# Token mixing: angles three tiles and turns four tiles ahead, issued behind each step's token products

**Profiler page.** How to read it: one execution, slowest core, us unless ns; L and a number is a source line. 1 busy time by engine, 2 the same in 40 slices (tenths; PEclk the granted TensorE clock), 3 DMA queues, 4 the chain that set the end, 5 groups by cost and what they waited for, 6 DMA issues and landing times.

```text
span 656.3 us, 14120 instructions
## 1 busy us (share of the span) xinstructions
PE 642.2 (98%) x4016; PEld 549.2 (84%) x4016; DVE 417.7 (64%) x1008; ACT 295.7 (45%) x777; POOL 251.9 (38%) x322
## 2 busy tenths in 40 slices
PE   7999999999899999999999999999999999999995
PEld 5777777777688888888888888899999999999993
DVE  4887877878765365544646357869757557458450
ACT  6877877777443232232242323443344244243231
POOL 4745655555032212231131311356445445445420
PEclk9999999999999999999999999999999999999998
DMA  7667567675321136213522246330520220120011
GB/s 241 215 210 248 193 219 242 190 241 189 114 64 34 36 93 192 64 32 96 168 56 64 80 134 205 113 113 1 192 97 33 65 96 33 64 96 32 17 48 53
DMA packets 61337, 76.71 MB, mean 117 GB/s; under 512 B 4208, under 2 KB 41328, under 8 KB 61296
## 3 DMA queue, kind: packets, MB, share of 16 engines
q1 hardware_dynamic: 61296, 76.24, 36.1%
HBM read 51.06 MB, written 25.17 MB: 116 GB/s over the span
## 4 chain that ended last, share of the span: by engine, by line
PE 95%; issue 1%; DMA 1%; DVE 1%; POOL 0%; SPq 0%; POOLq 0%; ACT 0%; DVEq 0%
PE acc L1506 31%; PE ps_p L1555 18%; PE ps_th L1495 10%; PE ps_o L1595 10%; PE ps_s L503 8%; PE ps_t L529 7%; PE ps_y L552 7%; PE ps_o L566 2%; PE ps_x L1484 2%; PE ps_o L568 1%; DMA q_sb<-qT 1%; DMA x_res<-xT_scratch 1%; POOL g_lo L1148 0%; PE ps_t L512 0%; POOLq L110 0%
## 5 line engine op out<-in xcount | busy, mean ns | idle before, releaser
L1116 POOL TENSOR_TENSOR z_lo<-z_raw,z_hi 128x512 fp32r<-128x512 f32 x47 | 61.4, 1326 | 207.8 <-ACT z_hi L1193 207.8
L1506 PE MATMUL acc<-w2h,z_hi 128*128 128x512 f32 (+1 forms) x384 | 131.2, 342 | 0.0
L1506 PE MATMUL acc<-w2l,z_hi 128*128 128x512 f32 (+1 forms) x384 | 129.3, 337 | 0.0
L1506 PE MATMUL acc<-w2h,z_lo 128*128 128x512 f32 (+1 forms) x384 | 129.3, 337 | 0.0
L333 ACT ACTIVATE probs<-masked,neg_max 128x260 f32<-128x260 f32 (+1 forms) x192 | 92.6, 484 | 34.1 <-DVE neg_max L402 34.0
L402 DVE CUSTOM_DVE_ANT_0 masked<-ps_s,mask 128x260 f32<-128x260 f32 (+1 forms) x192 | 68.8, 403 | 34.7 <-PE ps_s L503 31.6
L1506 PEld LDWEIGHTS acc<-w2h,z_lo 128*128 128x128 f32 x384 | 72.8, 190 | 8.0
L1506 PEld LDWEIGHTS acc<-w2h,z_hi 128*128 128x128 f32 x384 | 72.8, 190 | 7.9
L1506 PEld LDWEIGHTS acc<-w2l,z_hi 128*128 128x128 f32 x384 | 72.9, 190 | 7.8
L1309 DVE TENSOR_TENSOR xT_lo<-ps_x,xT_hi 128x512 fp32r<-128x512 f32 x24 | 16.6, 690 | 79.0 <-ACT xT_hi L1177 79.0
L1419 DVE SCALAR_TENSOR_TENSOR ps_g<-m_raw,conv_w,ps_g 128x384 f32<-128x384 f32 x112 | 62.0, 616 | 0.2
(11 more groups left out here) (95 smaller groups left out, 1427.2 us busy)
## 6 DMA issues: line engine op xcount, KB each, us to landing
v_sb<-vP SPq DMA_DIRECT2D x16, 384.0 KB, 4.8
x_scratch<-x_sb SPq DMA_DIRECT2D x16, 384.0 KB, 2.6
x_nat<-x_scratch SPq DMA_DIRECT2D x24, 256.0 KB, 2.8
xT_scratch<-xT_raw SPq DMA_DIRECT2D x24, 256.0 KB, 2.2
x_res<-xT_scratch SPq DMA_DIRECT2D x24, 256.0 KB, 3.2
uT_scratch<-u_sb SPq DMA_DIRECT2D x24, 256.0 KB, 2.3
uT<-uT_scratch SPq DMA_DIRECT2D x8, 768.0 KB, 4.4
out<-o_sb SPq DMA_DIRECT2D x24, 256.0 KB, 2.0
```

Source lines behind the costliest of these rows:

```text
L1116: nc.gpsimd.tensor_tensor(z_lo[s % ZR][:, part, :], z_raw[:, part, :], z_hi[s % ZR][:, part, :].bitcast(F32), ALU.subtract).then_inc(z_lo_ ...
L1506: last = nc.tensor.matmul(bank, l, r, start=first and s == 0 and m == 0 and a == 0, stop=s == T - 1 and m == 1 and a == 2, skip_group_chec ...
```

**Timings so far.**

| what | value |
|---|---|
| median of three runs | 658.62 us (657.51 to 659.02) |
| the profiled execution's own time | 657.9 us |
| its span in the profile | 656.3 us |
| TensorE busy | 642.2 us, 98% of the span |
| VectorE busy | 417.7 us, 64% |
| ScalarE busy | 295.7 us, 45% |
| GpSimd busy | 251.9 us, 38% |
| chain that ended last, TensorE's share | 95% |
| of it the token products (`acc`) | 31% |
| of it the angle products (`ps_th`) | 10% |

**Reference program.**

```python
def _moe_ref(x, w_theta, w_tok_r, w_tok_i, w_ch):
    theta = x @ w_theta
    cos_t, sin_t = (np.cos(theta), np.sin(theta))
    zr = x * cos_t
    zi = x * sin_t
    yr = np.einsum('ts,bsd->btd', w_tok_r, zr)
    yi = np.einsum('ts,bsd->btd', w_tok_i, zi)
    y = yr + yi
    u = x + y
    return (u + np.maximum(u @ w_ch, 0.0)).astype(np.float32)
```

**Modification.** The token loop of every engine works one tile further ahead: angle chains three tiles ahead of the step instead of two, turns four tiles ahead instead of three. On TensorE each step's token products now come first and the angle and the turn behind them. VectorE's `add_x` moves from behind the loop over steps to the start of step 5. SyncE's `store_xT` runs four tiles ahead, and its last `load_x` moves into step 5. At the seam three angles and four turns are made before the loop, and the second angle goes to accumulator bank 1 instead of `ps_th`. The dummy sine that loads the table writes to a tile of its own.

```diff
@@ seam, scalar
             mix.xT(0, 1)
             mix.sine_table()
+            mix.xT(0, 2)
+            mix.sine(0, 0)
             evac_y(PAIRS - 1, 2)
-            mix.xT(0, 2)
-            mix.sines(0, 0)
+            mix.cosine(0, 0)
             mix.z_parts(0, 0)
+            mix.xT(0, 3)
             mix.sines(0, 1)
             mix.z_parts(0, 1)
+            mix.sines(0, 2)
+            mix.z_parts(0, 2)
@@ seam, vector
             mix.xT(0, 2)
+            mix.z_parts(0, 0)
             normalise(PAIRS - 1, 1, IT - 1, False)
+            mix.cosine_lo(0, 0)
             mix.turns_out(0, 1)
-            mix.z_parts(0, 0)
-            mix.cosine_lo(0, 0)
             mix.angle(0, 1)
+            mix.xT(0, 3)
             mix.z_parts(0, 1)
+            mix.turns_out(0, 2)
+            mix.angle(0, 2)
+            mix.z_parts(0, 2)
@@ seam, tensor
             mix.turn(0, 1)
             mix.theta(0, 0)
+            mix.turn(0, 2)
+            mix.theta(0, 1)
             pv(PAIRS - 1, 1, 2, IT)
             turn_y(PAIRS - 1, 1, 1)
             turn_y(PAIRS - 1, 1, 2)
-            mix.turn(0, 2)
-            mix.theta(0, 1)
+            mix.theta(0, 2)
+            mix.turn(0, 3)
@@ the bank of an angle
+        def angle_bank(b, s):
+            return acc[1] if first_angle(b, s) == 1 else ps_th
+
+        def first_angle(b, s):
+            return s if isinstance(b, int) and b == 0 and s < 3 else None
@@ sync, token_body and what follows its loop
             for s in range(T):
                 if s > 0 and not last:
                     load_x(b + 1, s - 1)
+                if s == T - 1 and not last:
+                    load_x(b + 1, T - 1)
                 if last and s < len(W3_STEP):
                     for j in W3_STEP[s]:
                         load_w3(j)
-                if s < T - 3:
-                    store_xT(b, s + 3)
+                if s < T - 4:
+                    store_xT(b, s + 4)
                 elif not last:
-                    store_xT(b + 1, s + 3 - T)
+                    store_xT(b + 1, s + 4 - T)
                 if s == T - 2:
                     for j in range(RR):
                         load_res(b, j)
             if last:
                 load_u(0, 1)
             for j in range(T):
                 sp.wait_ge(u_done, T * (b + 1) + j + 1)
                 sp.sem_inc(sp_gate2, 1)
                 sp.dma_start(bank_of(uT_scr, b, j), two_halves(u_sb[j % RR], j)).then_inc(u_out[j % RR], 16)
                 if j < T - RR:
                     load_res(b, j + RR)
-            if not last:
-                load_x(b + 1, T - 1)
@@ vector, token_body (scalar's and gpsimd's steps shift in the same way)
             for s in range(T):
+                if s == T - 1:
+                    if last:
+                        dve.wait_ge(conv_in, 16)
+                        dve.wait_ge(halo_zero, 1)
+                        relu_conv(0, 0)
+                    for j in range(T):
+                        if last and j < CB:
+                            gated(0, 0, j)
+                        add_x(b, j)
+                if s < T - 4:
+                    xT(b, s + 4)
+                elif not last:
+                    xT(b + 1, s + 4 - T)
                 if s < T - 3:
-                    xT(b, s + 3)
+                    chain(b, s + 3)
                 elif not last:
-                    xT(b + 1, s + 3 - T)
-                if s < T - 2:
-                    chain(b, s + 2)
-                elif not last:
-                    chain(b + 1, s + 2 - T)
+                    chain(b + 1, s + 3 - T)
@@ tensor, theta
-            wait_count(pe, r_part_done, n)
+            wait_count(pe, r_part_done, n if first_angle(b, s) is None else n - 1)
+            bank = angle_bank(b, s)
@@ tensor, tokens
                 if s == 0:
                     pe.wait_ge(u_done, T * b + j + 1)
+                    if j == 1:
+                        pe.wait_ge(r_part_done, T * b + 2)
@@ tensor, token_body
             for s in range(T):
-                if s < T - 2:
-                    theta(b, s + 2)
-                elif not last:
-                    theta(b + 1, s + 2 - T)
-                if s < T - 3:
-                    turn(b, s + 3)
-                elif not last:
-                    turn(b + 1, s + 3 - T)
                 if last and s == T - 1:
                     first_channels()
                 tokens(b, s)
+                if s < T - 3:
+                    theta(b, s + 3)
+                elif not last:
+                    theta(b + 1, s + 3 - T)
+                if s < T - 4:
+                    turn(b, s + 4)
+                elif not last:
+                    turn(b + 1, s + 4 - T)
```

More of the change, by code:

```diff
@@ L57 @@
 PoolMix = namedtuple("PoolMix", "constants chain run")
-ScalarMix = namedtuple("ScalarMix", "begin sine_table xT sines z_parts run")
+ScalarMix = namedtuple("ScalarMix", "begin sine_table xT sine cosine sines z_parts run")
 VectorMix = namedtuple("VectorMix", "begin xT turns_out angle z_parts cosine_lo run")
@@ L252, in _ @@
             mix.store_xT(0, 2)
+            mix.store_xT(0, 3)
             for s in range(2):
@@ L317, in _ @@
             mix.chain(0, 1)
+            mix.chain(0, 2)
             mix.run()
@@ L877, in mixing @@
         conv_w = own("conv_w", [P, CB, TAPS], SMALL_AT + 32)
+        table_out = own("table_out", [P, 1], SMALL_AT + 128)
         w_hi = w3h + [place(nc, tag + "w3_hi2", [P, CB, C], F32R, chain_at)]
@@ L1095, in begin @@
         def begin():
-            for t in range(3):
+            for t in range(4):
                 store_xT(0, t)
@@ L1177, in xT, with sine @@
             nc.scalar.copy(xT_hi[s % XR][:], ps_x[:]).then_inc(xT_hi_done, 1)
-        def sines(b, s):
+        def sine(b, s):
             n = T * b + s
@@ L1183, in sines, with cosine @@
             nc.scalar.activation(sin_cos[:, 0, :], r_in[:], ACT.Sin).then_inc(sin_done, 1)
+        def cosine(b, s):
+            n = T * b + s
             act.wait_ge(abs_done, n + 1)
@@ L1186, in sines @@
                                  scale=-1.0).then_inc(cos_done, 1)
+        def sines(b, s):
+            sine(b, s)
+            cosine(b, s)
         def z_parts(b, s):
@@ L1280, in sine_table @@
             act.wait_ge(const2, 1)
-            nc.scalar.activation(sin_cos[:, 0, 0:1], half_pi[:], ACT.Sin)
+            nc.scalar.activation(table_out[:], half_pi[:], ACT.Sin)
         def begin():
@@ L1286, in begin @@
             xT(0, 1)
+            xT(0, 2)
             sines(0, 0)
             z_parts(0, 0)
-            xT(0, 2)
+            xT(0, 3)
             chain(0, 1)
+            chain(0, 2)
         def run():
@@ L1300, in run @@
             channel_batches(act, channel_body)
-        return ScalarMix(begin, sine_table, xT, sines, z_parts, run)
+        return ScalarMix(begin, sine_table, xT, sine, cosine, sines, z_parts, run)
     def vector(dve):
@@ L1315, in turns_out @@
             dve.wait_ge(theta_done, n + 1)
-            nc.vector.tensor_scalar(k_big[:], ps_th[:], 1.0 / (2 * PI), ROUND, ALU.mult,
+            bank = angle_bank(b, s)
+            nc.vector.tensor_scalar(k_big[:], bank[:], 1.0 / (2 * PI), ROUND, ALU.mult,
                                     ALU.add).then_inc(k_big_done, 1)
@@ L1320, in turns_out @@
             dve.wait_ge(k_int_done, n + 1)
-            nc.vector.scalar_tensor_tensor(out=r_part[:], in0=k_int[:], scalar=-TWO_PI_HI, in1=ps_th[:],
+            nc.vector.scalar_tensor_tensor(out=r_part[:], in0=k_int[:], scalar=-TWO_PI_HI, in1=bank[:],
                                            op0=ALU.mult, op1=ALU.add).then_inc(r_part_done, 1)
@@ L1389, in token_body @@
                         split_w3(j)
[L1390 to L1397, removed]
         def relu_add(b, c, k):
@@ L1494, in theta @@
                 for a, (l, r) in enumerate(split_passes(x, (w2h[:, cols], w2l[:, cols]))):
-                    last = nc.tensor.matmul(ps_th[:], l, r, start=k == 0 and a == 0,
+                    last = nc.tensor.matmul(bank[:], l, r, start=k == 0 and a == 0,
                                             stop=k == CB - 1 and a == 2)
@@ L1613, in begin @@
             theta(0, 1)
+            theta(0, 2)
+            turn(0, 3)
         def run():
```

**Estimate beforehand.** TensorE was taken to bound the kernel, busy 98% of the span. From 658.6 us, minus 3.8 at the seam, plus 12 to 15 for three batch boundaries, it forecast about 668 us, range 660 to 678 us.

**Outcome.** New time over old: 1.0178, so slower.

The changed kernel took 669.55 us (668.75 to 672.36, 4 runs) against 658.58 us before; the ratio is 1.0178, 95% interval 1.0149 to 1.0207, so it is slower by 1.5% to 2.1%.

A forecast was written before the change was run, and what follows sets the result against it.

The forecast's parts named there:

- The seam gives 3.8 us: Seam from attention to token mixing: TensorE's 1.96 us hole and 1.85 us of slow-clock products are recovered, 3.8 us, once.
- On TensorE, ScalarE and VectorE the loop only rotates and costs nothing: Batch loop: the order on these three engines stays what it was, only rotated; the sum holds no cost for it.
- The late residual loads come 5 us later: Step 5, SyncE: waiting for the next batch's turned tile 3 moves the first late load from 247.74 to about 252.7.
- TensorE stalls 1.7 and 1.4 us for accumulator banks 3 and 4 and up to 1 us for the next angle, about 4 us per batch boundary: Batch boundaries: late sums and a late VectorE stall TensorE, about 4 us each, 12 us over three.
- Perhaps some more by a lowered clock, 0 to 3 us: Behind the holes at the batch boundaries: a lowered clock may add to the 12 us, making 12 to 15.
- If the loads land in 3 us, only the first stall is left, about 5 us in all: Batch boundaries: late loads landing in 3 us, not 4.9 us, leave only the first stall, about 5 us in all.
- The way to the other side that the prediction named: Batch boundaries: undercounted slack hides SyncE's later loads, only the seam counts, 654.8 us; faster by over 0.2% had chance 0.07.

**Why the prediction was right.**

It said 668 us in a range of 660 to 678 us and slower with a chance of 0.88; the kernel took 669.55 us, and the mechanism was the one named. The main cause is the place of one store in SyncE's list. The changed SyncE waits, in step 5 of each batch, for the turned tile 3 of the next batch, and only then stores the sums and loads the last three residual tiles. With that store alone put behind the sums' stores, and all else as in the changed kernel, the kernel took 654.74 us instead of 669.55 us; with SyncE's part of the change alone in the kernel before, it took 670.42 us against 658.33 us.

- *The seam gives 3.8 us.* It gave 3.76 us in the trace of the changed kernel, and the kernel with the store put behind was 3.6 us faster than the kernel before, 654.74 against 658.33. TensorE's hole of 1.96 us is gone: the second angle has a bank of its own, so its products run earlier, and attention products that stood before them now run behind them, for 2.08 us, while VectorE reads that angle. The third angle's products run in 2.81 instead of 4.60 us, since the clock stays at 1.00. That second part need not be there in every execution of the kernel before: with the seam as it was and SyncE's part alone, the same hole of 1.95 us was followed by a clock of 1.00. The 19 executions of the kernel before fit this: the five with a mean clock of 0.993 or 0.994 took 658.70 to 660.05 us, the five with 0.997 and more 655.39 to 657.89 us.
- *On TensorE, ScalarE and VectorE the loop only rotates and costs nothing.* From the first token product to the last batch's step 3 the kernel with the store put behind took 242.23 us, the kernel before 242.21 us.
- *The late residual loads come 5 us later.* Measured from the next batch's first token product, the first of them moved from -3.07 to +2.05 us, 5.1 us. SyncE issued nothing in between: it stood at its wait from 243.3 to 249.5 us, with three finished sums ready from 246.0 on. That agrees with the Trainium skill, "DMA: Bandwidth & Descriptors", section "Anatomy of one DMA — SWDGE (gpsimd) path": "DMA engines do not wait on semaphores", the wait is made by the engine that issues, before it issues. The section is about GpSimd's path; the trace here shows it for SyncE.
- *TensorE stalls 1.7 and 1.4 us for accumulator banks 3 and 4 and up to 1 us for the next angle, about 4 us per batch boundary.* The total is right, its parts are not. The first boundary, at full clock, lost 4.05 us; its stalls were 2.03, 0.56 and 0.65 us, the first a little longer, the second much shorter. The addition of bank 4 ended 8.3 us behind the first token product, where 8.6 us was reckoned, and TensorE reached bank 4 at 7.8 us and not at 7.2 us, because its first stall was 0.3 us longer and because the six products behind a stall took 1.66 us instead of 1.4 us. The three stalls make 3.24 of the 4.05 us that this boundary lost; the other 0.8 us are lost at the restart behind each of them, which the sum had not named. With SyncE's part alone, the two boundaries at full clock lost 4.47 and 4.51 us, to 3.6 and 3.7 us of idle. That an unnamed term filled up what the stalls fell short of is luck; that a boundary costs 4 to 4.5 us is not.
- *Perhaps some more by a lowered clock, 0 to 3 us.* That was about the right size. In the profiled execution the second and the third boundary had stalls of only 2.72 and 2.40 us, but with a granted clock of 0.50 over 6.7 and 6.6 us they lost 5.86 and 5.69 us, 1.8 and 1.6 us more than the boundary at full clock. This was the slowest of four executions, with a mean clock of 0.987. The two with a mean clock of 0.998, as high as in the kernel without stalls, took 668.75 and 668.96 us. So the stalls and restarts at full clock carry nearly all of the loss, and by these differences, an estimate, the clock adds about 0.7 us to the median of 669.55 us and 3.5 us to the slowest.
- *If the loads land in 3 us, only the first stall is left, about 5 us in all.* The condition did not come about: at the first boundary of the changed kernel VectorE could start on the three late tiles 3.4, 4.5 and 4.6 us after the issue of their loads. What was tried is another thing, to issue them early: ahead of the store, with the sums' stores still behind it, the kernel took 656.99 us, and only 0.4 us of waiting per boundary was left, for a slot that the first store of a sum frees.

The way to the other side that the prediction named, slack enough to hide SyncE's lateness, would have needed 5.1 us. Before, the addition of bank 3 ended at 251.4 and TensorE wanted it at about 254.9: 3.5 us of slack.

What stays open: the part behind the token stage is 0.7 to 0.9 us longer in all four kernels whose SyncE works four tiles ahead, wherever the store stands; there TensorE waits 1.0 to 1.2 us for `m_raw`, a tile of the next block that VectorE makes, instead of 0.4 us. In the changed kernel the residual load in the chain there took 4.25 us against 3.38 before. Why that load is slower was not tried. Open is also why the clock fell behind some boundaries and not behind others.

**What to carry to other kernels.**

When a loop is rotated so that work runs one tile further ahead, check every engine's list by itself: the order among the compute engines can stay the same while a DMA issuer gets a wait for a later producer in front of work that is already due. Put the transfers that someone waits for soonest first, and those that nobody waits for (here a store whose data is read a batch later) last; the same change with that one store moved is 0.5% faster instead of 1.8% slower. For an engine that is busy all the time, price a late operand from its slack at each bank in turn, and add the restarts behind the holes. The clock behind them can differ from one execution to the next, so a price read from one profile is checked against the mean clocks of the other executions.

**What was not expected of the hardware.**

Whether the granted clock falls behind a hole is not decided by the length of the hole in these traces. At the seam, 1.96 us of idle was followed by a clock of 0.63 in mean over the next 4.60 us in the kernel before, and 1.95 us of the same idle by 1.00 with SyncE's part alone. Behind waits of 2.03, 0.56 and 0.65 us at the first boundary of the changed kernel it stayed at 1.00. Behind a wait of 1.80 us at the second and of 1.88 us at the third it fell to 0.50, 1.5 and 1.3 us after the restart, and stayed there for 6.7 and 6.6 us, over a second wait of 0.92 and 0.52 us. With SyncE's part alone it stayed at 1.00 behind 1.63 and 1.34 us at the third boundary, and fell for 3.3 us behind 1.95 us at the second. The Trainium skill, "TensorE: Matmul & The Clock Gate", section "What's actually happening", states that the clock goes by how busy the array has been recently, at one of two levels, 1.2 or 2.4 GHz. The two levels are what the rows show: 0.50 and 1.00, and the 0.63 is a mean over 3.5 us at the lower and the rest at the upper level. By these rows a hole of 2 us is a risk of some 1.6 to 1.9 us more, not a fixed price.

A wait costs TensorE more than its idle time: at the first boundary 4.05 us were lost to 3.24 us of idle in three holes, 0.27 us extra for each, at full clock throughout. With SyncE's part alone it was 0.27 to 0.29 us for each at the first and the third boundary.
